# First batch: next head's unit 0 scores ahead of the last turnings, two units normalised on ScalarE, the keys' low part on GpSimd

## What was changed

In ALONE_ORDER the item S0 moves ahead of T2p and T3p. Units 0 and 3 of a first-batch head are normalised by ScalarE: VectorE still takes the reciprocal of the row sums, then ScalarE multiplies each row by it in a Copy with a scale. The low part of the keys is subtracted by GpSimd in the first batch, right behind the queries' low part, instead of by VectorE. Five first-batch lags differ: exponential 2 items behind instead of 1, values' high part 2 instead of 1, keys' low part 0 instead of 3, decay 3 instead of 1, values' low part 2 instead of 0. The second numbers, those of the later batches, are the same.

```diff
--- before.py
+++ after.py
@@ -134,7 +134,8 @@
 
 
 
-ALONE_ORDER = "T2p T3p S0 S1 S2 P0p S3 T0 P1p T1"
+ALONE_ORDER = "S0 T2p T3p S1 S2 P0p S3 T0 P1p T1"
+ON_SCALAR = (0, 3)
 FIRST_ORDER = "g T0 g g S3 T1 g g g T2 g g T3 g"
 ORDERS = ["g g g S0 S1 P0p g S2 P1p T0 g g g T1 S3 g g T2 g g T3",
           "g g S0 g P0p S1 g S2 g g g T0 P1p g S3 g T1 g g T2 T3"]
@@ -185,11 +186,11 @@
 
 
 
-LAG = {"exp": (1, 1), "turned_hi": (0, 0), "x_hi": (0, 0), "sigmoid": (0, 0), "qk_hi": (0, 2),
-       "v_hi": (1, 1), "g_hi": (0, 1), "gated_hi": (2, 2), "bias": (0, 0),
-       "turned_lo": (0, 1), "x_lo": (0, 1), "add": (0, 1), "norm": (2, 2), "k_lo": (3, 3),
-       "silu": (1, 1), "value": (1, 1), "gated_lo": (2, 3), "decay": (1, 1),
-       "q_lo": (0, 1), "v_lo": (0, 2), "g_lo": (1, 1)}
+LAG = {"exp": (2, 1), "turned_hi": (0, 0), "x_hi": (0, 0), "sigmoid": (0, 0), "qk_hi": (0, 2),
+       "v_hi": (2, 1), "g_hi": (0, 1), "gated_hi": (2, 2), "bias": (0, 0),
+       "turned_lo": (0, 1), "x_lo": (0, 1), "add": (0, 1), "norm": (2, 2), "k_lo": (0, 3),
+       "silu": (1, 1), "value": (1, 1), "gated_lo": (2, 3), "decay": (3, 1),
+       "q_lo": (0, 1), "v_lo": (2, 2), "g_lo": (1, 1)}
 LAGS = 4
 
 
@@ -339,7 +340,7 @@
         s_vhi = sem("v_hi_done"); s_vlo = sem("v_lo_done")
         s_cqh = sem("cum_col_picked"); s_dsum = sem("decay_summed"); s_dec = sem("decay_done")
         s_score = sem("scores_done"); s_bias = sem("scores_biased"); s_exp = sem("exp_done")
-        s_den = sem("den_done"); s_rec = sem("rec_done"); s_norm = sem("probs_normed")
+        s_den = sem("den_done"); s_rec = sem("rec_done"); s_norm = sem("probs_normed"); s_norma = sem("probs_normed_alone")
         s_pt = sem("probs_turned"); s_pth = sem("probs_t_hi_done"); s_ptl = sem("probs_t_lo_done")
         s_pv = sem("values_summed"); s_xh = sem("x_hi_done"); s_xl = sem("x_lo_done")
         s_rh = sem("route_hi_done"); s_rl = sem("route_lo_done")
@@ -441,6 +442,23 @@
         def alone_scores(i, j):
 
             return first_batch(i) and j < NH
+
+        def on_scalar(i, j, u):
+
+            return alone_scores(i, j) and u in ON_SCALAR
+
+        def normed(i, j, u):
+
+            mine = NU - len(ON_SCALAR)
+            if alone_scores(i, j):
+                return mine * j + len([x for x in range(u + 1) if x not in ON_SCALAR])
+            return heads(i, j, NU, u + 1) - len(ON_SCALAR) * NH
+
+        def k_lo(eng, i, j):
+
+            eng.wait_ge(s_qkhi, heads(i, j, 1, 1))
+            k = QKS[HD:PARTS, 1, :]
+            eng.tensor_tensor(k, QKRAW[HD:PARTS, 1, :], k.bitcast(F32), ALU.subtract).then_inc(s_klo, 1)
 
         def score_at(i, j, t):
             return (S_AT0 if alone_scores(i, j) else S_AT)[t]
@@ -741,6 +759,10 @@
 
                 if (kind, b) == ("S", 3) and head_exists(i, a + 1) and behind(i, lag, "q_lo"):
                     q_lo(i, a + 1)
+                if (kind, b) == ("S", 3) and first_batch(i) and behind(i, lag, "k_lo"):
+                    pool.wait_ge(s_qlo, heads(i, a + 1, 1, 1))
+                    k_lo(pool, i, a + 1)
+                    pool.wait_ge(s_klo, heads(i, a + 1, 1, 1))
                 if (kind, b) == ("T", 0) and behind(i, lag, "v_lo"):
                     pool.wait_ge(s_vhi, heads(i, a, 1, 1))
                     pool.tensor_tensor(VL[:, :, HD:2 * HD], VRAW[:], VH[:, :, HD:2 * HD].bitcast(F32),
@@ -796,6 +818,16 @@
                                           accum_out=PSUMS[0:r, par, t:t + 1])
                 last.then_inc(s_exp, 1)
 
+            def norm_alone(i, j, u):
+
+                par = j % 2
+                act.wait_ge(s_rec, heads(i, j, NU, u + 1))
+                for t in UNITS[u]:
+                    r = ROWS[t]
+                    p = PRB[0:r, POS[t]:POS[t] + KEYS[t]]
+                    last = act.activation(p, p, ACT.Copy, scale=PREC[0:r, par, t:t + 1])
+                last.then_inc(s_norma, 1)
+
             def turned_hi(i, j, u):
 
                 act.wait_ge(s_pt, heads(i, j, NU, u + 1))
@@ -875,6 +907,8 @@
             def work(i, lag, kind, a, b):
                 if kind == "S" and behind(i, lag, "exp"):
                     exps(i, a, b)
+                if kind == "S" and on_scalar(i, a, b) and lag == 3:
+                    norm_alone(i, a, b)
                 if kind == "T" and behind(i, lag, "turned_hi"):
                     turned_hi(i, a, b)
                 if kind == "P" and behind(i, lag, "x_hi"):
@@ -1013,6 +1047,8 @@
                     .then_inc(s_den, 1)
                 dve.wait_ge(s_den, heads(i, j, NU, u + 1))
                 dve.reciprocal(PREC[0:r, par, t:t + k], PDEN[0:r, par, t:t + k]).then_inc(s_rec, 1)
+                if on_scalar(i, j, u):
+                    return
                 dve.wait_ge(s_rec, heads(i, j, NU, u + 1))
                 for t in UNITS[u]:
                     r = ROWS[t]
@@ -1025,12 +1061,6 @@
                 for (lo, src), (hi, _) in zip(turned(i, u, PTL), turned(i, u, PTH)):
                     last = dve.tensor_tensor(lo, src, hi.bitcast(F32), ALU.subtract)
                 last.then_inc(s_ptl, 1)
-
-            def k_lo(i, j):
-
-                dve.wait_ge(s_qkhi, heads(i, j, 1, 1))
-                k = QKS[HD:PARTS, 1, :]
-                dve.tensor_tensor(k, QKRAW[HD:PARTS, 1, :], k.bitcast(F32), ALU.subtract).then_inc(s_klo, 1)
 
             def x_lo(i, j, k):
                 dve.wait_ge(s_xh, heads(i, j, 2, k + 1))
@@ -1059,8 +1089,8 @@
 
                 if kind == "S" and behind(i, lag, "norm"):
                     norm(i, a, b)
-                if (kind, b) == ("S", 3) and head_exists(i, a + 1) and behind(i, lag, "k_lo"):
-                    k_lo(i, a + 1)
+                if (kind, b) == ("S", 3) and head_exists(i, a + 1) and behind(i, lag, "k_lo") and not first_batch(i):
+                    k_lo(dve, i, a + 1)
                 if kind == "G" and behind(i, lag, "silu"):
 
                     dve.wait_ge(s_sig, steps(i, a, GF, b + 1))
@@ -1129,7 +1159,7 @@
                 dve.tensor_tensor(w[:, S4], w[:, A12], w[:, S2], ALU.subtract).then_inc(s_ws, 1)
 
             dve.sem_inc(s_ya, KT)
-            k_lo(-1, 0)
+            k_lo(dve, -1, 0)
             batches(dve, work)
 
 
@@ -1349,7 +1379,10 @@
 
             def turn(i, j, u):
 
-                pe.wait_ge(s_norm, heads(i, j, NU, u + 1))
+                if on_scalar(i, j, u):
+                    pe.wait_ge(s_norma, len(ON_SCALAR) * j + ON_SCALAR.index(u) + 1)
+                else:
+                    pe.wait_ge(s_norm, normed(i, j, u))
 
                 need(pe, s_ptl, heads(i, j, NU, u - 1))
                 if u < 2 and not first_batch(i):
```

## The computation

```python
# attention: 4 batches x 8 heads, 576 tokens, head size 64
scores = scale * np.matmul(q, k.transpose(0, 1, 3, 2))
cum = np.cumsum(log_f, axis=-1)
decay = cum[:, :, :, None] - cum[:, :, None, :]
scores = np.where(causal, -1000000000.0, scores + decay)
scores = scores - np.max(scores, axis=-1, keepdims=True)
attn = np.exp(scores)
attn = attn / (np.sum(attn, axis=-1, keepdims=True) + 1e-09)
x = np.matmul(attn, v)
# gated layer: 2304 tokens, 512 -> 1536 -> 512
g = x @ w_gate
x = (g * (1.0 / (1.0 + np.exp(-g))) * (x @ w_val)) @ w_out
# experts: E = 8, 512 -> 1024 -> 512, P from the balanced routing
for e in range(E):
    out += P[:, e:e + 1] * (np.maximum(x @ w1[e], 0.0) @ w2[e])
```

## Baseline

| what | value |
|---|---|
| time, median of three runs | 2270.21 us |
| profiled execution, its own time | 2270.36 us |
| its span in the profile | 2268.6 us |
| PE busy | 2206.6 us (97%) |
| DVE busy | 1619.3 us (71%) |
| ACT busy | 1047.9 us (46%) |
| POOL busy | 1196.7 us (53%) |
| load of raw queries and keys, issue to landing | 4.4 us median |

### One profiled run, no edit

The page is one execution under the profiler, slowest core; times in us unless marked ns, Lnnn a source line. Parts: engine busy times, 40 slices in busy tenths (PEclk is TensorE's granted clock), DMA queues, the critical chain, the costliest instruction groups (busy, mean ns, idle before and its releaser), DMA issues.

```text
span 2268.6 us, 34798 instructions
## 1 busy us (share of the span) xinstructions
PE 2206.6 (97%) x12570; PEld 2023.5 (89%) x12570; DVE 1619.3 (71%) x3445; ACT 1047.9 (46%) x1884; POOL 1196.7 (53%) x977
## 2 busy tenths in 40 slices
PE   5799999999999999999999999999999999999999
PEld 4699999999999888888889889898898888988988
DVE  6879889889877677766677666666677666666665
ACT  5667767767733334333343333333443333333332
POOL 6656656656447335454455554544556545445443
PEclk8799999999999999999999999999999999999999
DMA  5333333333231021212212222122122321221221
GB/s 143 92 96 109 111 97 109 112 96 109 75 100 57 29 72 59 75 56 75 72 59 75 91 68 75 56 75 73 58 75 64 95 75 56 75 74 58 75 65 66
DMA packets 142011, 178.58 MB, mean 79 GB/s; under 512 B 10448, under 2 KB 112848, under 8 KB 138768
## 3 DMA queue, kind: packets, MB, share of 16 engines
q1 hardware_dynamic: 141840, 176.36, 25.7%
HBM read 171.53 MB, written 4.79 MB: 78 GB/s over the span
## 4 chain that ended last, share of the span: by engine, by line
PE 83%; DVE 7%; ACT 3%; issue 3%; DMA 2%; POOL 1%; SPq 0%; DVEq 0%; POOLq 0%; ACTq 0%
PE psum L1317 50%; PE psum L1457 30%; PE psum L1385 2%; DMA qk_raw<-qk 1%; PE psum L1363 1%; DVE gated_hi L1080 1%; DVE gated_lo L1083 1%; ACT probs L795 1%; DVE probs_t_lo L1026 1%; DVE probs L1002 1%; DVE qk_split L1033 1%; DVE probs L1020 1%; POOL decay L682 1%; ACT L795 1%; ACT L884 1%
## 5 line engine op out<-in xcount | busy, mean ns | idle before, releaser
L711 POOL TENSOR_TENSOR w_pieces_lo<-w_pieces,w_pieces_hi 128x768 fp32r<-128x768 f32 x192 | 406.5, 2139 | 731.7 <-DVE w_pieces L1129 731.7
L1250 DVE SCALAR_TENSOR_TENSOR acc<-psum,route_p,acc 128x512 f32<-128x512 f32 x516 | 385.6, 748 | 235.5 <-PE psum L1317 235.2
L1317 PE MATMUL psum<-u_hi,hidden_lo 128*128 128x512 f32 x1152 | 457.4, 397 | 0.0
L1317 PE MATMUL psum<-u_lo,hidden_hi 128*128 128x512 f32 x1152 | 455.0, 395 | 0.0
L1457 PE MATMUL psum<-x_pieces_hi,w_pieces_hi 128*128 128x384 f32 x1344 | 449.5, 334 | 0.0
L1457 PE MATMUL psum<-x_pieces_hi,w_pieces_lo 128*128 128x384 f32 x1344 | 449.1, 334 | 0.0
L1317 PE MATMUL psum<-u_hi,hidden_hi 128*128 128x512 f32 x1152 | 448.0, 389 | 0.0
L913 ACT ACTIVATE hidden_hi<-z 128x384 fp32r<-128x384 f32 x288 | 148.9, 524 | 417.7 <-DVE z L1219 208.0
L839 ACT ACTIVATE w_pieces_hi<-w_pieces 128x768 fp32r<-128x768 f32 x192 | 183.4, 955 | 253.3 <-DMA w_pieces<-w_expert 207.0
L1457 PEld LDWEIGHTS psum<-x_pieces_hi,w_pieces_hi 128*128 128x128 f32 x1344 | 252.5, 188 | 23.9
L1457 PE MATMUL psum<-x_sums_lo,w_pieces_hi 128*128 128x384 f32 x768 | 258.2, 336 | 0.0
(11 more groups left out here) (134 smaller groups left out, 4250.6 us busy)
## 6 DMA issues: line engine op xcount, KB each, us to landing
w_pieces<-w_expert SPq DMA_DIRECT2D x192, 256.0 KB, 3.2
u_raw<-w_expert SPq DMA_DIRECT2D x96, 512.0 KB, 4.7
g_raw<-w_gated SPq DMA_DIRECT2D x24, 1024.0 KB, 5.0
qk_raw<-qk SPq DMA_DIRECT2D x64, 288.0 KB, 4.4
g_raw<-w_gated SPq DMA_DIRECT2D x24, 512.0 KB, 3.7
neg_cum_rows<-neg_cum SPq DMA_DIRECT2D x32, 288.0 KB, 4.6
out<-acc SPq DMA_DIRECT2D x18, 256.0 KB, 3.4
v_raw<-v_main SPq DMA_DIRECT2D x32, 128.0 KB, 2.1
```

What stands on the lines that cost most here:

```text
L711: pool.tensor_tensor(WL[n % 2][:, a:b, :], WR[n % 2][:, a:b, :], WH[n % 2][:, a - A22:b - A22, :].bitcast(F32), ALU.subtract).then_inc(s_w ...
L1250: dve.scalar_tensor_tensor(out=acc, in0=y, scalar=p, in1=acc, op0=ALU.mult, op1=ALU.add)\
L1317: last = pe.matmul(out_ap, a, b, start=start and i == 0, stop=stop and i == len(passes) - 1)
```

## Forecast, written ahead of the run

VectorE was taken to pace the first batch; with its relief mostly moved, overlap would bring heads from 12.0 to about 11.2 us, times eight 6 us saved. Predicted 2264 us against 2268.6, 8 in 10 between 2256 and 2271.

## Timing with the edit

Run time stayed within half a per cent, down by 0.28%.

The changed kernel takes 2264.82 us (median of 12 runs, 2262.62 to 2266.29), the kernel before, measured beside it, 2271.07 us (median of 12, 2267.0 to 2273.25). The ratio is 0.9972 with a 95% interval of 0.9964 to 0.9981: 6.25 us, 0.28%, faster. The profiled execution of the changed kernel spans 2261.0 us against 2268.6 us.

The account below looks back on a forecast made before the run.

Parts of the forecast that it names:

- VectorE, the fullest, paces it: First batch: VectorE, busy 82.30 of 100 us, sets the pace at about 12 us a head; TensorE mostly waits for it.
- The loads of the engines: First batch after the change: VectorE some 64 us, ScalarE some 75, GpSimd some 80.
- Unit 0's multiplication: First-batch normalising of unit 0, taken off VectorE: put near 4.5 us of the about 18 us leaving it.
- ScalarE's added copies: First batch: three scaled copies a head on ScalarE, one of 0.77 us and two of about 0.4, 13 us in all.
- the keys' low part on GpSimd: First batch: this subtraction costs GpSimd 1.42 us, as its 128x576 one does, 11.4 us more in all.
- The relief is mostly moved: First batch: work leaving VectorE lands on ScalarE and GpSimd, so the fullest engine stays near 80 us; what remains is overlap.
- 11.2 us a head: First batch: following one head through the new orders gives about 11.2 us instead of 12.0.
- Eight times 0.8 us: First batch: eight heads, each about 11.2 us instead of 12.0, together save 6 us.
- TensorE work that the change leaves alone: Everything after the first-batch stage: TensorE work the change does not touch, with no saving put down.
- The opposite case: First batch: split, queries' part, keys' part and load form a serial ring, 0.7 us more a head, 2276 us; slower given 0.12.

## Review

### Why the prediction was right

The forecast was 2264 us, with 2256 to 2271 us as the range, and the kernel took 2264.82 us, 6.25 us less than the kernel before (2271.07 us). The size, the place and most of the mechanism held, and one premise was wrong. That the forecast is off by less than 1 us is partly luck: the heads gained more than was put down for them, and two terms that it didn't have, one of each sign, nearly cancelled.

**What made the kernel faster.** In the attention of the first batch a head takes 11.15 us instead of 12.18 us (mean over seven, by the starts of ScalarE's split of queries and keys). The cause is the early scores together with an early low part of the keys; the first alone did harm, and the second without the first (with the normalising on ScalarE) brought nothing. The next head's unit 0 scores run on TensorE while turnings 2 and 3 still lack their data, and the turnings' wait for the low part of the turned probabilities falls from 16.0 to 0.8 us in the stage. This pays only if the operands of those scores are ready by then. With the order alone, and the keys' low part late in VectorE's queue, the kernel took 2281.44 us, 11 us more than before: the scores waited 25.0 us and held the turnings up behind them. With everything of the change but the keys' low part, which stood two items behind on VectorE, it took 2269.05 us, no gain. With that same part on VectorE but right behind the split it took 2263.93 us, all of the gain. So for the keys' low part the place in the queue made it, and not the engine. One thing is left open: every kernel with the new order that was at least as fast as the one before also has the four other new lags (exponential, decay and both parts of the values, one or two items later). With the keys' low part late in both, the kernel with these lags and the normalising on ScalarE took 2269.05 us and the one with neither 2281.44 us, 12.4 us more. No run has the order and the early low part with the old lags, so what these lags add isn't known.

**The premise that failed: "VectorE, the fullest, paces it".** VectorE's busy 82.30 of 100 us were read as the bound. But with both moves off VectorE made alone, in the old order and with the old lags, VectorE's work fell from 10.5 to 8.1 us a head, and the kernel took 2272.22 us, no faster (ratio 1.0008, 0.9999 to 1.0017): the turnings then waited 28.8 us for ScalarE's normalising instead. And with all normalising put back on VectorE, the changed kernel has 10.0 us of VectorE work a head instead of 8.3, and its heads come 11.30 us apart instead of 11.15. (These are VectorE's busy microseconds over seven heads, divided by seven.) What paced the kernel before was a chain through all engines. VectorE was the largest part of it, and the largest single piece was a transfer that the forecast left out for this kernel: the load of the raw queries and keys, 30.4% of the chain from 30 to 95 us. It can't start until VectorE has taken the keys' low part, late in its queue, and the next head's split waits for it. From the chain of the kernel before (start us, us):

```profile
46.79 0.77 DVE qk_split L1033
...
48.08 4.62 DMA qk_raw<-qk
...
52.72 1.17 ACT qk_split L809
```

With the early low part this load is issued earlier, and from 40 to 88 us it doesn't stand in the chain of the changed kernel at all. That this is part of the gain is likely but not shown: with the moves alone the low part was early too, the splits waited less for the load (3.5 against 5.3 us), and nothing was gained. TensorE's clock is not the cause of the faster heads: over the seven heads it was granted 0.76 before, 0.78 after, and 0.86 with the moves alone, which gained nothing.

**The loads of the engines.** The forecast had VectorE at 64, ScalarE at 75 and GpSimd at 80 us. Measured in the same window: 69.64, 76.39 and 77.24 us. The window of the changed kernel holds some five microseconds of the next stage. Unit 0's multiplication, put near 4.5 us, was 5.7 us in the kernel before (410 and 297 ns a head for its two tiles). ScalarE's added copies were put at 13 us and took 13.3; the keys' low part on GpSimd was put at 1.42 us by that engine's larger subtraction and took 1.44. The Trainium skill (GPSIMD Engine Reference, 3.1 Elementwise) gives 1.96 times VectorE's time for a two-input addition of 2048 fp32 elements; here the 64x576 subtraction took 1440 ns against 755 ns for VectorE's undisturbed one, 1.91 times, and the trace agrees.

**"The relief is mostly moved", 11.2 us a head.** This held: 11.15 us. GpSimd is the engine that it moved to. On its timeline in the changed kernel, starts of the queries' low part:

```profile
51.30 1.42 POOL L714 TENSOR_TENSOR qk_split<-qk_raw,qk_split 128x576 fp32r<-128x576 f32 x1
...
62.52 1.57 POOL L714 TENSOR_TENSOR qk_split<-qk_raw,qk_split 128x576 fp32r<-128x576 f32 x1
...
73.60 1.42 POOL L714 TENSOR_TENSOR qk_split<-qk_raw,qk_split 128x576 fp32r<-128x576 f32 x1
```

These and the next two (at 84.73 and 95.84 us) come every 11.1 to 11.2 us, with nothing waited for before them, and from 40 to 88 us, about half of the stage, the chain of waits runs through GpSimd alone. Yet GpSimd is not the only wall. With 1.44 us a head taken off it, the heads came 11.24 us apart, held by a slower subtraction on VectorE and by the row sums, ScalarE's normalising and turning 3 behind it. So two chains of nearly equal length seem to stand there; no run removes both.

**The terms that were missing.** Eight times 0.8 us gave 6 us. The seven measured heads gave 7.20 us, 1.03 us each. From the last split to the gated layer 1.92 us were given back, 16.47 us instead of 14.55. The values' first half, 7.25 us behind the split before, starts 9.09 us behind it after. On the timeline of the changed kernel:

```profile
101.50 0.86 POOL L768 TENSOR_TENSOR v_lo<-v_raw,v_hi 128x320 fp32r<-128x320 f32 x1
...
102.47 0.55 PE L1418 MATMUL psum<-probs_t_hi,v_hi 128*128 128x256 f32 x1 [1.07 <-issue]
```

TensorE stands 1.07 us here. The trace names no releaser, but the program makes this product wait for the values' low part, which GpSimd, late in its queue, ends at 102.36 us, 0.11 us before. The rest of the 1.92 us is not traced to one cause. And 2.08 us came from where the forecast had nothing, "TensorE work that the change leaves alone": the first gated products ran at a granted clock of 0.51 in the profile before (115 to 120 us) and 1.00 after, over the same work. Whether each execution before the change has the slow stretch isn't known, as the marks come from one profile a kernel. Of the profiles of six variants, five show the first gated product at 0.40 us, as after the change, and one, with the early low part on VectorE, at 0.61 us, as before it; that profiled execution took 2266.9 us, the longest of seven with a median of 2263.93 us. So the slow stretch may come and go between executions of one kernel, and how much of the 6.25 us it is stays open. The profiled spans differ by 7.6 us and the medians by 6.25.

**The opposite case**, a serial ring of split, two low parts and load that would have cost 0.7 us a head, did not come. One of its waits is there, 11.3 us of unit 0's scores for the keys' low part, but the other end of the ring got looser and not tighter: the splits waited 0.7 us for the load, against 5.3 us before the change.

**The normalising on ScalarE** is, beside that, a small part, with all else as changed. Put back on VectorE, it raised the spacing by 0.15 us and the time by 2.3 us (0.9985 of the kernel before, 0.9976 to 0.9993, against 0.9972, 0.9964 to 0.9981); that it is worth something is likely, not shown.

### What to carry to other kernels

On an engine that takes its work in order, an item moved forward to fill a wait must have its operands by then, or it turns the wait into a longer one: move its producer forward in the producer's queue first. A busy share of 82% is not yet a bound; here 18 us of work came off that engine for nothing until order and lags changed with it. A share also misleads when the pace changes: compare the work per head, not per 100 us. Distances between producer and consumer (here the lags) belong to one order: with the new ones in the old order the kernel took 2284.4 us, with the old ones 2272.22 us. And where a buffer is loaded anew only after its last reader, that reader's place in its queue sets the start of the load.

### What the runs showed of the hardware

VectorE's subtraction of two SBUF tensors, 64x576, took 755 ns or up to 1.96 us, and the traces show when. If it started while GpSimd was in a subtraction of its own, it ended 0.6 us after GpSimd's had ended, however long that still ran, but never in less than 755 ns; if it started first, it took its 755 ns. With the early low part on VectorE it started behind GpSimd's queries' part in every head of the window and took 1566 ns in the mean, 1.11 to 1.81 us, against 911 ns in the kernel before. GpSimd's computation of the decay did the same, only shorter: beside it the subtraction took 0.90 to 1.19 us (keys' low part late on VectorE). VectorE's one-input multiplication, 128x512, took 0.49 or up to 1.65 us in the same way, and ended 0.28 us after GpSimd. From the timeline of the kernel before:

```profile
88.91 1.40 POOL L696 TENSOR_TENSOR qk_split<-qk_raw,qk_split 128x576 fp32r<-128x576 f32 x1
88.94 1.65 DVE L1020 TENSOR_SCALAR probs<-probs,prob_rec 128x512 f32<-128x512 f32 x1
```

GpSimd ends at 90.31 and VectorE at 90.59 us. The addition of the decay, 64x576, which reads one operand from PSUM, took 745 ns before and 747 ns after the change, also where it started beside a GpSimd subtraction (0.75 us at 16.69 us, with GpSimd in its subtraction from 16.55 us on, after the change). The Trainium skill (GPSIMD Engine Reference, 1. Specifications) says that GpSimd's SBUF interfaces are shared with VectorE, with contention for instructions in a two-port mode or with two SBUF inputs. The rows of the subtraction and of the addition agree; that the multiplication, with one SBUF tensor, runs in a two-port mode is in no row here.
